# Attention scores of a matrix-memory layer: one product per head in two row groups, in place of three products against a block-diagonal q tile

**Profile.** How to read it: one execution, slowest core, us unless ns; L and a number is a source line. 1 busy time by engine, 2 the same in 40 slices (tenths; PEclk the granted TensorE clock), 3 DMA queues, 4 the chain that set the end, 5 groups by cost and what they waited for, 6 DMA issues and landing times.

```text
span 634.1 us, 10634 instructions
## 1 busy us (share of the span) xinstructions
PE 588.4 (93%) x3842; PEld 573.1 (90%) x3842; DVE 285.8 (45%) x607; ACT 215.3 (34%) x468; POOL 212.4 (33%) x238
## 2 busy tenths in 40 slices
PE   0989999999999999999999999999889398899995
PEld 0868889999999999999999999999889398899895
DVE  7268876323332332233223324244425089866362
ACT  5235564212321331133123213214115077646330
POOL 9555539101101110111011011231216157874451
PEclk9999999999999999999999999999979799999999
DMA  6487534941101101110111011120144347774300
GB/s 188 119 207 181 155 152 139 369 190 46 33 12 47 45 3 42 45 47 0 45 45 45 1 47 47 38 81 12 76 141 147 105 136 229 255 231 154 118 15 18
DMA packets 25914, 63.56 MB, mean 100 GB/s; under 512 B 3310, under 2 KB 15543, under 8 KB 25876
## 3 DMA queue, kind: packets, MB, share of 16 engines
q1 hardware_dynamic: 23956, 58.98, 29.3%
q0 software_dynamic: 1920, 4.07, 1.8%
HBM read 52.16 MB, written 13.11 MB: 103 GB/s over the span
## 4 chain that ended last, share of the span: by engine, by line
PE 84%; issue 5%; POOL 3%; DMA 3%; SPq 1%; DVE 1%; ACT 1%; POOLq 0%; DVEq 0%; ACTq 0%
PE bank L507 28%; PE bank L522 12%; PE bank L523 12%; PE bank L524 12%; PE bank L510 5%; PE bank L509 5%; PE bank L445 3%; PE bank L473 2%; DMA g_rows<-g_saved_rows 1%; PE bank L577 1%; PE bank L432 1%; PE bank L636 1%; PE bank L455 1%; PE bank L463 1%; SPq L315 1%
## 5 line engine op out<-in xcount | busy, mean ns | idle before, releaser
L745 ACT ACTIVATE h_hi<-bank 128x384 fp32r<-128x384 f32 x192 | 94.4, 492 | 324.0 <-PE bank L510 323.7
L1161 DVE SCALAR_TENSOR_TENSOR h_lo<-bank,h_hi 128x384 fp32r<-128x384 f32 x192 | 105.5, 556 | 143.4 <-ACT h_hi L745 141.3
L522 PE MATMUL bank<-w_hi_even,h_hi 128*128 128x320 f32 x264 | 81.7, 309 | 0.0
L524 PE MATMUL bank<-w_hi_even,h_lo 128*128 128x320 f32 x264 | 81.6, 309 | 0.0
L523 PE MATMUL bank<-w_lo_even,h_hi 128*128 128x320 f32 x264 | 81.5, 309 | 0.0
L872 POOL TENSOR_TENSOR w_lo_odd<-stage,w_hi_odd 128x512 fp32r<-128x512 f32 x24 | 31.3, 1304 | 149.2 <-DVE w_hi_odd L1126 119.6
L872 POOL TENSOR_TENSOR w_lo_even<-stage,w_hi_even 128x512 fp32r<-128x512 f32 x24 | 31.4, 1308 | 144.2 <-DVE w_hi_even L1126 119.6
L522 PE MATMUL bank<-w_hi_odd,h_hi 128*128 128x320 f32 x248 | 77.4, 312 | 1.4 <-DVE h_lo L1161 1.4
L523 PE MATMUL bank<-w_lo_odd,h_hi 128*128 128x320 f32 x248 | 76.6, 309 | 0.0
L524 PE MATMUL bank<-w_hi_odd,h_lo 128*128 128x320 f32 x248 | 76.6, 309 | 0.0
L507 PE MATMUL bank<-xt_hi,w_hi_odd 128*128 128x384 f32 (+2 forms) x192 | 64.3, 335 | 10.4 <-issue 10.4
(11 more groups left out here) (162 smaller groups left out, 1165.8 us busy)
## 6 DMA issues: line engine op xcount, KB each, us to landing
stage<-w_moe SPq DMA_DIRECT2D x48, 704.0 KB, 4.0
slot_rows<-empty_row SPq DMA_DIRECT2D x1, 4632.0 KB, 20.0
x_slot<-slot_rows SPq DMA_DIRECT2D x24, 193.0 KB, 3.9
qk_rows<-qk_t SPq DMA_DIRECT2D x12, 360.0 KB
kv<-kv_tok SPq DMA_DIRECT2D x12, 324.0 KB
q_diag<-q_t SPq DMA_DIRECT2D x36, 60.0 KB
sig<-o_tok SPq DMA_DIRECT2D x2, 960.0 KB, 6.8
out<-empty_row SPq DMA_DIRECT2D x2, 960.0 KB, 18.6
```

The costliest lines, as they stand in the source:

```text
L522: pe.matmul(ps_y[n][:, 0:X], h_hi[:, f, rows], w2_hi[w][:, f, :], start=(f == 0), stop=False)
L524: mm = pe.matmul(ps_y[n][:, 0:X], h_lo[:, f, rows], w2_hi[w][:, f, :], start=False, stop=(f == FT - 1))
L745: act.activation(h_hi[:, f, :], ps_h[f % 3][:, 0:BLOCK], ACT.Relu).then_inc(h_hi_done, 1)
L1161: dve.scalar_tensor_tensor(h_lo[:, f, :], ps_h[f % 3][:, 0:BLOCK], 0.0, h_hi[:, f, :].bitcast(F32), ALU.max, ALU.subtract).then_inc(h_done, 1)
```

**Old kernel.**

| what | before |
|---|---|
| median of 3 runs | 634.91 us |
| lowest and highest run | 634.17, 637.78 us |
| span of the profiled execution | 634.1 us (its own time is not listed apart; the lowest run is 634.17) |
| attention, up to the first expert product | 93.4 us |
| a settled unit of attention | 5.60 us |
| PE, PEld, DVE, ACT, POOL busy | 588.4, 573.1, 285.8, 215.3, 212.4 us |

**Computes.**

```python
for t in range(S):
    m_new = np.maximum(f_gate[:, :, t] + m, i_gate[:, :, t])
    f_stab = np.exp(f_gate[:, :, t] + m - m_new)
    i_stab = np.exp(i_gate[:, :, t] - m_new)
    C = f_stab[..., None, None] * C + i_stab[..., None, None] * np.einsum('bhd,bhe->bhde', vt, kt)
    n = f_stab[..., None] * n + i_stab[..., None] * kt
    h_tilde = np.einsum('bhde,bhe->bhd', C, qt)
    denom = np.maximum(np.abs(np.einsum('bhd,bhd->bh', n, qt))[..., None], 1.0)
    y[:, :, t] = sigmoid(o_gate[:, :, t]) * h_tilde / denom
# y as 1536 tokens x 320 features, then
x = moe1(y)    # 4 experts, all tokens: relu(x @ w1) @ w2, weighted
out = moe2(x)  # 8 experts, each token to one of them
```

**Change tried.** Scores are now one product per head: k rows against q rows of that head, 40 rows by 128 columns. q and k come from the host in pairs of heads, the even head at partitions 0 to 39, the odd one at 64 to 103 (qk_pair), and the two are issued alternately, even heads into bank 0, odd ones into bank 1. There are two score signals in place of three, both raised by the products of the last pair. pmat is made in two instructions of four heads each, and P·V takes heads 0, 2, 4, 6 and then 1, 3, 5, 7, with the second half of the gate rows ahead of head 1. q_diag and its clears are gone; q as plain rows stays for the product with the state. A unit has four loads and not five.

```diff
-    CONST_DIAG, CONST_SET, CONSTS = 4, 11, 23
-    UNIT_LOADS = 16 * 5
+    CONST_SET, CONSTS = 7, 19
+    UNIT_LOADS = 16 * 4
...
-        q_diag = [sb(f"q_diag{i}", [GR, 3, IN_GROUP * P], F32, att) for i in range(4)]
-        qk_rows = [sb(f"qk_rows{i}", [GR, 2, 3, P], F32, att) for i in range(4)]
+        qk_pair = [sb(f"qk_pair{i}", [HALF + D, 2, PAIRS, P], F32, att) for i in range(4)]
+        q_rows = [sb(f"q_rows{i}", [GR, 3, P], F32, att) for i in range(4)]
...
-        ps_s = bank[0:3]
+        ps_s = bank[0:2]
...
-                for h in range(IN_GROUP):
-
-                    own = slice(h * D, (h + 1) * D)
-                    sp.dma_start(q_diag[j][own, :, h * P:(h + 1) * P], q_t[u, own]).then_inc(unit_in[j], 16)
-                sp.dma_start(qk_rows[j][:], qk_t[u]).then_inc(unit_in[j], 16)
+                for s in range(2):
+
+                    sp.dma_start(qk_pair[j][s * HALF:s * HALF + D], qk_pair_t[u, s]).then_inc(unit_in[j], 16)
+                sp.dma_start(q_rows[j][:], q_t[u]).then_inc(unit_in[j], 16)
...
-            sp.wait_ge(pool_const, CONST_DIAG)
             load_unit(0, 0)
...
-                for g in range(3):
-                    lo = NEW[g] * P
-                    pe.matmul(ps_s[g][:, lo:IN_GROUP * P], qk_rows[j][:, 1, g, :], q_diag[j][:, g, lo:],
-                              start=True, stop=True).then_inc(s_ready, 1)
+                for g in range(PAIRS):
+                    for s in range(2):
+
+                        rows = slice(s * HALF, s * HALF + D)
+                        mm = pe.matmul(ps_s[s][:, g * P:(g + 1) * P], qk_pair[j][rows, 1, g, :], qk_pair[j][rows, 0, g, :],
+                                       start=True, stop=True)
+                        if g == PAIRS - 1:
+                            mm.then_inc(s_ready, 1)
...
-                    mm = pe.matmul(ps_before[:, o:o + GV - lo], qk_rows[j][:, 0, g, :], state[b][par][:, g, lo:],
+                    mm = pe.matmul(ps_before[:, o:o + GV - lo], q_rows[j][:, g, :], state[b][par][:, g, lo:],
...
-                for g in range(3):
-                    if g == 1 and not last:
-                        spread_g(i, r + 1, 1)
-                    pe.wait_ge(p_done, 12 * i + (3 * r + g + 1))
-                    for h in range(BASE[g] + NEW[g], BASE[g] + IN_GROUP):
+                for s in range(2):
+                    pe.wait_ge(p_done, 8 * i + (2 * r + s + 1))
+                    for h in range(s, HEADS, 2):
+                        if h == 1 and not last:
+                            spread_g(i, r + 1, 1)
                         mm = pe.matmul(ps_in[:, h * V1:(h + 1) * V1], pmat[:, h, :], v41[j][:, h, :], start=True, stop=True)
...
-            act.wait_ge(p_done, 3)
+            act.wait_ge(p_done, 2)
...
-            for t, value in (*((q[:], 0.0) for q in q_diag), (rows3[:], 0.0), (ident[:], 0.0), (c_select[:], 0.0),
+            for t, value in ((rows3[:], 0.0), (ident[:], 0.0), (c_select[:], 0.0),
...
-                for g in range(3):
-                    lo, h = NEW[g], BASE[g] + NEW[g]
-                    dve.wait_ge(s_ready, 12 * i + (3 * r + g + 1))
-                    dve.tensor_tensor(pmat[:, h:BASE[g] + IN_GROUP, :].rearrange("s h t -> s (h t)"),
-                                      ps_s[g][:, lo * P:IN_GROUP * P],
-                                      dmat[b][:, h:BASE[g] + IN_GROUP, :].rearrange("s h t -> s (h t)"),
+                for s in range(2):
+                    dve.wait_ge(s_ready, 8 * i + (2 * r + s + 1))
+                    dve.tensor_tensor(pmat[:].rearrange("p (g s) t -> p s g t", s=2)[:, s],
+                                      ps_s[s][:].rearrange("p (g t) -> p g t", g=PAIRS),
+                                      dmat[b][:].rearrange("p (g s) t -> p s g t", s=2)[:, s],
                                       ALU.mult).then_inc(p_done, 1)
...
+    def pair(a):
+
+        return units(a).reshape(C * B, H // 2, 2, P, D).transpose(0, 2, 4, 1, 3)
...
+        "qk_pair_t": np.stack([pair(inputs["q"]), pair(inputs["k"])], axis=3),
         "q_t": by_feature(inputs["q"]),
-        "qk_t": np.stack([by_feature(inputs["q"]), by_feature(inputs["k"])], axis=2),
```

More of the change, by code:

```diff
@@ L39, with build_kernel @@
 P = 128
-def build_kernel(nc, gates, o_tok, q_t, qk_t, kv_tok, probs, w_moe1, w_moe2, w_gate, out, capacity):
+def build_kernel(nc, gates, o_tok, qk_pair_t, q_t, kv_tok, probs, w_moe1, w_moe2, w_gate, out, capacity):
     BH, S = gates.shape[1:]
     CHUNKS = S // P
-    HEADS, D = 8, qk_t.shape[1] // 3
+    HEADS, D = 8, q_t.shape[1] // 3
+    PAIRS = HEADS // 2
+    HALF = P // 2
     BATCHES = BH // HEADS
```

**Forecast.** PE was taken to bound the kernel, busy for 93% of the span. Terms 2.2 + 1.0 + 2.4 + 5.8 + 0.5 = 11.9 us off 634.1 gave 622.2, forecast as a 623.0 us median, range 618.5 to 632.5.

**After the run.** Faster: a run takes 1.6% less time than it did.

The changed kernel took 626.59 us as a median of four runs (623.95 to 629.12), the kernel before 635.49 us; the ratio is 0.984 with a 95% interval from 0.980 to 0.988. Six more runs of the same kernel later gave 629.83 us (625.80 to 631.04) and a ratio of 0.990 (0.987 to 0.993). By these medians the change saves 8.9 and 5.3 us (the kernel before took 635.14 us beside the second series), and its own runs are spread over 7 us. The forecast was 623.0 us in a range from 618.5 to 632.5. Experiments 1 to 4, 5 to 8 and 9 to 12 ran in three series on different chips. Their ratios are to the kernel before in the same series; a difference of microseconds between series is the weaker comparison.

A forecast was written before the change was run, and what follows sets the result against it.

The forecast's parts named there:

- The second row group: Scores in settled units: passes on two row groups run side by side, 1.01 us plus 0.14 for switching, saving 0.65.
- rival D: DVE becomes the bound in settled units, holding the period at 5.2 us: about 626 to 627 us, chance 0.12.
- The start: Before unit 0: without POOL's 4.04 us of clears, the gates' transposes start earlier, 2.2 us gained (bounds 2.2 and 3.6).
- POOL's constants are done at 11.0 us: Step for the kernel's start: with the clears gone, the forty products run from 11.0 us in place of 15.0.
- The collision foreseen for g_split: At the start, POOL's 1.80 us product moves onto DVE's last steps and makes DVE wait until 12.85, 1.3 us late.
- Unit 0 and what follows: Unit 0's slow-clock scores save 1.7 us; products behind them may then meet the slow clock, so 1.0 (0.5 to 1.7).
- a low granted clock in attention: Sign that would make the forecast wrong: a low granted clock in the attention stage; no size given.
- The loads: Lighter unit loads cut PE's 2.82 us stall ahead of unit 4's gate rows to 0 to 0.8: 2.4 us gained.
- All later queues have slack: Load step in attention: after that stall no later queue costs time, since SP's other waits are for PE.
- B: Rival: score passes run one after the other, 1.80 + 0.14 us a unit, no overlap: 631.6 us, chance 0.24.
- C: Rival: weight loads no longer hide behind score products, a pass costs 0.104 + 0.112 us: 650 us, chance 0.08.
- A: The forecast case: score row groups side by side, 4.7 to 5.1 us a unit, 619 to 626 us, chance 0.56.

The follow-up runs named there:

- experiment 2: Changed kernel with the loops over pairs and halves exchanged, all four even heads' score products before the four odd ones: 650.83 us, ratio 1.020.
- experiment 12: Kernel before with one edit, the 704 KB weight piece issued behind the last unit's loads: 636.42 us, ratio 1.002.
- Experiment 4: Changed kernel with four clears of 120 x 1152 put back on POOL ahead of its constants: 628.32 us, ratio 0.990.
- Experiments 3: Changed kernel with 24 filler products on PE behind unit 0's scores, ahead of unit 1's gate rows: 624.43 us, ratio 0.983.
- 9: The changed kernel itself run again, without any edit: 629.83 us, ratio 0.990.
- 11: Changed kernel with 24 filler products behind unit 0's scores, unit 1 loaded early and the 704 KB weight piece issued late: 625.28 us, ratio 0.984.
- experiment 6: Changed kernel with unit 1's first gate rows no longer waiting for ACT's exponentials of unit 0: 629.72 us, ratio 0.990.
- 1: Changed kernel with the odd heads' scores left out, even heads' rows multiplied twice, all on partitions 0 to 39: 674.33 us.
- 10: Changed kernel with 24 extra products on PE ahead of unit 0's first gate rows: 631.27 us, ratio 0.989.
- experiment 5: Changed kernel with three q loads per unit added, into a tile that nothing reads: 633.09 us, ratio 0.999.
- run 658: Not a label but a time: the shortest of four runs of the changed kernel with even heads' rows multiplied twice, 657.99 us.

**Why the prediction was right.**

**The second row group.** Shown. The forecast was 1.01 us for the passes side by side, with 0.14 us for going in and out; measured are 1.09 and 0.20. The unit saves 0.51 us and not 0.65, because both terms were a little short. The same count fits experiment 2: one pass behind the other with one seam is 15 slots, 1.68 us at the forecast's 0.112 us, and 1.64 were measured. The Trainium skill ("TensorEngine Tiling (Array Packing)", Key Properties) speaks of a drain at a change of tiling mode; the 0.20 us at L432 in all three orders is in keeping with it, and no run separates a drain from other causes.

**DVE as the next bound (rival D).** Not reached. PE has no wait for comb_done in a settled unit, and DVE's two pmat instructions take 686 ns each, 1.37 us where three took 1.53. The groups by form of four settled units:

```profile
L1070 DVE TENSOR_TENSOR pmat<-bank,dmat 128x512 f32<-128x512 f32 x8 | 5.2, 686 | 1.4 <-PE bank L447 1.4
L1106 DVE SCALAR_TENSOR_TENSOR den<-total 128x8 f32<-128x8 f32 x4 | 2.8, 691 | 0.0
```

DVE is busy 4.58 of 5.09 us, and den still waits for POOL.

**The start.** The sum had 2.2 us for it; unit 0 starts 2.8 us earlier, but by another way. The step that failed is "POOL's constants are done at 11.0 us". It took the selects' times from a stretch in which DVE had ended its work; beside DVE they take 1.0 and not 0.3 us, and the constants end at 13.8. The collision foreseen for g_split, POOL's product holding DVE up, didn't come, as DVE was through at 13.76. The other 1.6 us are clock: L416 and the first gate rows took 2.49 and 1.15 us before and 1.35 and 0.45 here. Two rows of before, and the same two of experiment 12 (L414 and L430 there), in which nothing differs from before up to this point:

```profile
20.27 2.49 PE bank L416 x12
22.76 1.15 PE bank L432 x2
```

```profile
20.14 1.35 PE bank L414 x12
21.49 0.44 PE bank L430
```

Experiment 4 has 1.35 us too. So this part belongs to the execution and not to the change: unit 0 of experiment 12 starts at 21.98 us, 1.7 before that of the earlier trace rows's execution. Only 1.2 us of the start are the change's, and that the sum's 2.2 came out near 2.8 is luck.

**Unit 0 and what follows.** This is the step that was wrong. "The products behind them may in turn meet the slow clock" was priced at 0.7 us of 1.7. In the profiled execution units 0 and 1 lost 4.2 us against before where the sum had a gain of about 1.7, because PE ran 13 us at half clock. It is the bulk of what the forecast misses: experts at 86.93 us and not near 81.5. The prediction had named a low granted clock in attention as a sign of being wrong, and it came. Experiments 3, 9 and 11 bear out that the loss is real, as units 0 and 1 take 10.8 to 10.9 us there and not 16.6; 11, where the clock never falls and no load is late, ends attention 6.6 us earlier. What makes it fall isn't settled. It fell with PE never idle (6, and for long in 1). It fell behind a wait of 1.1 us in the changed kernel and stayed up through the same wait in 9 and 10. It fell behind waits of 0.7 to 2.6 us (3, 5, 6, 9, 10), but in the kernel before it stayed up behind the 2.82 us stall: the unit after it takes 5.59 us, as settled ones do. My theory that the wait for ACT alone is to blame doesn't hold after experiment 6.

**The loads.** Forecast 2.4 us from the stall. In the pair of profiles it is 3.1 us, unit 3's 3.6 less the 0.5 of the scores. The inputs of that term were rougher than it shows: a unit holds 824 KB and not 832, and the packets of attention fall from 9515 to 6036, not to under half. The extra loads of experiment 5 take 3.3 to 6.5 us back. But 12 shows that the stall can go and the time stay: a faster attention asks for its first units' loads sooner, and runs into the queue at unit 2 or at unit 4's gate rows (3, 6, 9, 10). "All later queues have slack" held for SP's waits and not for kv of unit 2.

**Rivals B and C.** B's price was far too low. One row group after the other is not 631.6 us but 674 (1; its shortest run 658), or 651 (2). The passes take 1.98 us in 1 and 1.64 in 2 where B had 1.80, so they are the small part; in both profiles the clock stays low for much of attention. The right guess on overlap was worth about two and a half times the 8.6 us between A and B, or more. (B's optimistic end adds up to 628.5 and not 628.7.) C is out: even with all heads on one row group a pass costs 0.124 us and not 0.216.

**The number.** 626.6 and 629.8 us lie in the range, 3.6 and 6.8 us above the forecast. The range reached so far only because it took in D at 626 to 627 and B at 631.6, neither of which occurred; A's own range ended at 626. So the mechanism of the settled units was right, the hit of the range was in part luck, and the clock of the first units is the term that was sized wrong.

**What to carry to other kernels.**

Products on few rows gain from row groups only if neighbours in the instruction order belong to different groups; check it by one exchange of loops, and read the granted clock along with the lengths. When the bound engine gets faster in a stage, list who feeds its first steps: unit 2's kv was on time at a start of 37.6 us, and late at a start of 31.0. Work removed from an engine is worth its length only if what moves up takes no longer in its new place: here 4.04 us of clears brought 1.2.

**What was not expected of the hardware.**

- TensorE's clock can stay at the lower level for whole units with PE busy throughout: 11.30 of 11.30 us at 0.50, with the scores on 40 rows of one group (1).
- The column of the granted clock shows 1.00 in stretches whose rows take twice their time: in the kernel before up to 27 us, and in experiment 2 from 22 to 62 us (scores 3.02 us). In each trace this is the stretch ahead of the first fall that it records. There the durations decide.
- POOL's selects of tri and own_head take 0.98 and 1.02 us beside DVE's steps in SBUF, and 0.24 and 0.29 once DVE is through, with the same operands.
- The passes cost 0.068 us alternating between row groups, 0.103 with four in a row on each, 0.124 all on one, for the same 128 columns.
